# One column half of the array per head in a value product, and two pairs weighed behind each other

## The chip, the cores and the metric

The kernel runs on one core of a Trainium2 chip. The metric is the time on the device of one execution, in microseconds (us). The engines named below are TensorE (PE, the matrix engine; PEld are its weight loads), VectorE (DVE), ScalarE (ACT), GpSimd (POOL) and SyncE (SP, which issues the transfers). Each has a program of its own; they meet through semaphores.

## The reference

Windowed attention with a bias, then two feed-forward layers of the same form. The kernel must return `x` of the last line, in float32.

```python
# q, k, v: (2, 8, 768, 64); n_global = 8, n_local = 96
scores = q @ k.T / sqrt(64) + bias            # bias = -slope[head] * distance
scores = where(is_global | (0 <= rel < n_local), scores, -1e9)
a = exp(scores - max(scores));  a = a / (sum(a) + 1e-9)
x = (a @ v)  ->  (1536, 512)                  # heads side by side
x = (s * relu(x @ w_in)**2 + b) @ w_out       # w_in 512 x 2048, w_out 2048 x 512
x = relu(x @ w_in2)**2 @ w_out2
```

## The kernel before

**Tiling.** The 1536 tokens are 12 tiles of 128 (`tile`), six of each sequence, the two sequences in turn. The 8 heads are 4 pairs (`j`, 0 to 3); pair number `n` is 4 * tile + j, 48 in all. For a pair the 128 queries of a tile are scored against a window of 2 x 128 keys ("segments": the tile's own keys, and the ones before it with the global ones). Only in a window is attention kept: a program for the general case is there as well and isn't run with these sizes.

**Stages.** The first four tiles (16 pairs) and the scores of pair 16 are worked in the `lead`. After it comes the first feed-forward layer in three rounds `u` of 512 tokens, with 16 steps a round: a step `s` handles 128 of the 2048 hidden columns (`up`, then `down_hi` and `down_lo` of the step before). The work on the pairs of the coming tiles is laid beside the steps of rounds 0 and 1, one pair a step: step (u, g, j) scores pair n = 4 * (4 + 4u + g) + j. `rounds_with_attention` is this stage; it ends with the four first steps of round 2, of which only the very first still has a rest of a pair. The rest of round 2 and the second layer (`rounds_left`, `period`) hold no attention. The lead takes from 0 to about 41 us, the steps with a pair from 41 to 268 us.

**Numbers.** Products are made of float32 values split in a hi and a lo part of a shorter type (`F32R`), three matmuls each. The values' product is made in full float32, which the compiler turns into two matmul instructions ("passes") for each one in the text.

**A pair in a step, on TensorE** (`step`, line 790): `score_products` (line 547) into the bank `ps_s`; `weigh_scaled` (line 573) of the pair before, n - 1, into the bank `ps_b`; `up`; `down_hi`; `turn`, which calls `transpose_scaled` (line 563) and turns the probabilities of pair n into all four quarters of `ps_b`; `down_lo`. At the first step of a round after round 0 ("boundary") the order is: weigh, down of the step before, `up` with `turn` inside it.

`weigh_scaled` makes x transposed: the values are the weights (128 keys by the 2 x 64 columns of both heads), and the turned probabilities of both heads, 256 columns, stream through. Of the 128 x 256 result the two diagonal blocks of 64 x 128 are the two heads' x; the other half isn't read. `out_of_head` (line 367) picks a block.

**On the other engines.** ScalarE, in its `step` (line 994): a cast of `wout_hi`, `split_pair_hi` (line 944, two copies of 64 x 128 from `ps_b` into `x_hi`), the exponentials, a cast of the next `win_hi`, relu and square of the step's up product, and `copy_pt` (line 933), which copies the turned probabilities to `probs_t`, a buffer of two places (pair number modulo 2). VectorE (line 1457): `negated_scores`, `split_pair_lo` (line 1200, x minus its hi part, twice 64 x 128), `split_next` (the hi part of the next pair's q and k), `scale_probs`, `apply_gate`. GpSimd makes lo parts: of `win`, of k, of `wout`. The order on each engine is the order of the text, written by hand; each waits for the first instruction in its row.

**Semaphores at the place of the change.** `pt_ready` and `pt_copied` count turned and copied pairs, `pv_ready` weighed pairs, `xp_hi_done` and `xp_lo_done` the split parts of x. `turn` waits for `xp_lo_done`, since it overwrites `ps_b`. `load_values` of SyncE (line 408) waits until pair n - 4 is weighed (`pv_ready`), because the place of its values is used again; the loads of weights and of the next q and k stand behind it in SyncE's order.

Of the kernel before, what the change touches and what calls it, by code (L numbers as in the profile page):

```python
# [14 lines left out]
P = 128  # L15
# [8 lines left out]
def block_mixed_stack(nc, B, H, S, D, F, qk_in, v_in, w_in, sb_in, n_in, ident_in, out):  # L24
# [32 lines left out]
    with ExitStack() as ctx:  # L57
# [287 lines left out]
        def pair_work(u, g, j, attention):  # L345


            new = attention and u < L2 - 1 and not (u == 0 and is_first(g) and j == 0)
            pending = new or (attention and u == L2 - 1 and is_first(g) and j == 0)
            return new, pending, pending and is_first(g) and j == 0  # L350
# [12 lines left out]

        def x_of_head(x, tile, j, h):
            return xt_part(x, tile)[h * D:(h + 1) * D, j]

        def out_of_head(bank, h):
            return bank[h * D:(h + 1) * D, h * P:(h + 1) * P]

# [155 lines left out]
        def _(pe):  # L525
# [46 lines left out]

            def weigh_scaled(n, j, bank, v):

                pe.wait_ge(pt_copied, n + 1)
                for seg in range(2):
                    first = 2 * seg * VB + VB - D
                    last = nc.tensor.matmul(bank[:, 0:2 * P], v[:, first:first + 2 * D],  # L578
                                            probs_t[:, j % 2, 2 * seg * P:(2 * seg + 2) * P],
                                            start=(seg == 0), stop=(seg == 1))  # L580
                last.then_inc(pv_ready, 1)
# [35 lines left out]
            def up(u, s, g, j, attention=0, between=lambda: None):  # L617

                tokens = tokens_of(u)

                wait(pe, relu_done, s - 1)
                opens = is_first(g) and j == 0 and layer_of(u) == 0
                if opens:

                    if attention:
                        pe.wait_ge(xp_hi_done, 2 * HP * NG * u)
                    else:
                        pe.wait_ge(xt_hi_done, (tokens[0] + tokens[1]) // P)

                pe.wait_ge(win_hi_done, s + 1)  # L630
                o = ps_h[:, j % 2, 0:tokens[1]]
                for k in range(KC):
                    nc.tensor.matmul(o, win_hi[:, j % 2, k * P:(k + 1) * P], x_part(x_hi, k, tokens),  # L633
                                     start=(k == 0), stop=False)
                if opens:
                    if attention:
                        pe.wait_ge(xp_lo_done, 2 * HP * NG * u)
                    else:
                        pe.wait_ge(xt_lo_done, (tokens[0] + tokens[1]) // P)
                for k in range(KC):  # L640
                    nc.tensor.matmul(o, win_hi[:, j % 2, k * P:(k + 1) * P], x_part(x_lo, k, tokens),  # L641
                                     start=False, stop=False)
                between()
                pe.wait_ge(win_lo_done, s + 1)
                for k in range(KC):
                    last = nc.tensor.matmul(o, win_lo[:, j % 2, k * P:(k + 1) * P], x_part(x_hi, k, tokens),  # L646
                                            start=False, stop=(k == KC - 1))
                last.then_inc(h_ready, 1)
# [141 lines left out]
            def step(u, g, j, attention):  # L790
# [10 lines left out]
                if pending:  # L801
                    if isinstance(n, int) and n - 1 == LED:
                        pe.wait_ge(led_v_loaded[place(LED)], 16 * (LED // PLACES + 1))
                        weigh_scaled(LED, before_j, ps_b, led_values(LED))
                    else:
                        pe.wait_ge(v_loaded[before_j], 16 * (tile - LEAD + (1 if j > 1 else 0)))
                        weigh_scaled(n - 1, before_j, ps_b, values[:, before_j])

                def turn():
                    if new:  # L810
                        pe.wait_ge(xp_lo_done, 2 * scaled(n))
                        transpose_scaled(n, j, ps_b)
# [71 lines left out]
        def _(act):  # L884
# [58 lines left out]

            def split_pair_hi(n, tile, j, bank):
                act.wait_ge(pv_ready, n + 1)
                for h in range(2):
                    nc.scalar.copy(x_of_head(x_hi, tile, j, h), out_of_head(bank, h)).then_inc(xp_hi_done, 1)

# [45 lines left out]
            def step(u, g, j, attention):  # L994
# [8 lines left out]
                if pending:  # L1003
                    split_pair_hi(n - 1, tile - 1 if j == 0 else tile, (j - 1) % HP, ps_b)
                if new:
# [132 lines left out]
        def _(dve):  # L1138
# [60 lines left out]

            def split_pair_lo(n, tile, j, bank):  # L1200
                for h in range(2):
                    dve.wait_ge(xp_hi_done, 2 * scaled(n) + h + 1)
                    nc.vector.tensor_tensor(x_of_head(x_lo, tile, j, h), out_of_head(bank, h),
                                            x_of_head(x_hi, tile, j, h), ALU.subtract).then_inc(xp_lo_done, 1)

# [251 lines left out]
            def step(u, g, j, attention):  # L1457
# [10 lines left out]
                if pending:  # L1468
                    split_pair_lo(n - 1, tile - 1 if j == 0 else tile, (j - 1) % HP, ps_b)
                if new and not is_last_pair(u, g, j):  # L1470
# [263 lines left out]
```

## Time and profile before

| | |
|---|---|
| time, median of 3 runs | 616.73 us (616.61 to 616.75) |
| the profiled execution's own time | 616.41 us |
| its span, first to last instruction | 614.5 us |
| TensorE busy | 607.3 us (99%) |
| VectorE, ScalarE, GpSimd busy | 462.1, 395.2, 299.0 us |
| instructions | 11581 |

The span is what the profiler saw between the first and the last instruction; the execution's own time has 1.9 us around it. Busy times are sums over one engine's instructions. A matmul's length is recorded with its way through the array, so lengths of neighbours overlap; how fast they follow each other is read from their starts.

### The profile page before, as it was taken

What the parts mean: (1) busy time and instruction counts of PE and PEld (TensorE: products, weight loads), DVE (VectorE), ACT (ScalarE), POOL (GpSimd) and SP (SyncE); (2) the same over time, 40 slices, a digit from 0 to 9 for tenths busy, and PEclk for the clock granted to TensorE, in tenths of its full rate; (3) what the DMA queues carried; (4) which work ended last, traced back from release to release, by engine and by line L of the source; (5) the groups of instructions that cost most, each with busy time, mean ns of one, the idle gap of its engine ahead of it and who ended that gap; (6) DMA issues with size and microseconds to landing.
All of it is one profiled execution on the core that took longest, in us unless ns stands there. A gap on an engine that the chain in (4) does not pass through costs nothing.

```text
span 614.5 us, 11581 instructions
## 1 busy us (share of the span) xinstructions
PE 607.3 (99%) x3357; PEld 525.2 (85%) x3357; DVE 462.1 (75%) x994; ACT 395.2 (64%) x826; POOL 299.0 (49%) x227
## 2 busy tenths in 40 slices
PE   8999999999999999999999999999999999999997
PEld 6887888888888888888888898989899998989895
DVE  8778888888988788854965667667886668866664
ACT  5767766666767666663454467666685656866663
POOL 7236665555556666535655425443435252434341
PEclk9999999999999999999999999999999999999999
DMA  7977553222223221013332210000010000100001
GB/s 171 227 222 239 179 154 103 69 69 69 78 75 87 71 69 44 1 35 108 105 95 81 98 36 2 0 0 1 2 70 1 0 1 2 66 5 0 0 0 69
DMA packets 20047, 41.53 MB, mean 68 GB/s; under 512 B 3040, under 2 KB 9312, under 8 KB 20000
## 3 DMA queue, kind: packets, MB, share of 16 engines
q1 hardware_dynamic: 19424, 40.75, 22.9%
q8 instruction: 23, 0.38, 0.3%
q10 hardware_dynamic: 576, 0.20, 0.1%
q14 instruction: 24, 0.20, 0.1%
HBM read 37.80 MB, written 3.15 MB: 67 GB/s over the span
## 4 chain that ended last, share of the span: by engine, by line
PE 96%; DVE 2%; issue 1%; ACT 0%; POOL 0%; DVEq 0%; ACTq 0%; POOLq 0%
PE ps_y L669 14%; PE ps_y L661 14%; PE ps_y L663 14%; PE ps_h L633 7%; PE ps_h L641 7%; PE ps_h L646 7%; PE ps_b L578 4%; PE ps_h L860 4%; PE ps_h L859 4%; PE ps_h L858 4%; PE ps_b L569 2%; PE ps_s L860 2%; PE ps_s L859 2%; PE ps_s L858 2%; PE ps_y L605 1%; PE ps_s L558 1%
## 5 line engine op out<-in xcount | busy, mean ns | idle before, releaser
L661 PE MATMUL ps_y<-g_hi,wout_hi 128*128 128x512 f32 x384 | 150.2, 391 | 0.1
L663 PE MATMUL ps_y<-g_hi,wout_lo 128*128 128x512 f32 x384 | 149.9, 390 | 0.0
L669 PE MATMUL ps_y<-g_lo,wout_hi 128*128 128x512 f32 x384 | 106.1, 397 | 0.0
L1616 POOL TENSOR_TENSOR k_lo<-qk_raw,qk_hi 128x512 fp32r<-128x512 f32 x31 | 46.0, 1484 | 92.4 <-DVE qk_hi L1152 92.4
L1634 POOL TENSOR_TENSOR wout_lo<-w_raw,wout_hi 128x512 fp32r<-128x512 f32 x48 | 65.0, 1353 | 45.5 <-ACT wout_hi L1001 45.5
L661 PEld LDWEIGHTS ps_y<-g_hi,wout_hi 128*128 128x128 f32 x384 | 72.2, 188 | 15.0 <-issue 0.5
L663 PEld LDWEIGHTS ps_y<-g_hi,wout_lo 128*128 128x128 f32 x384 | 72.2, 188 | 14.3
L669 PEld LDWEIGHTS ps_y<-g_lo,wout_hi 128*128 128x128 f32 x384 | 69.9, 188 | 12.8
L1628 POOL TENSOR_TENSOR win_parts<-w_raw,win_parts 128x512 fp32r<-128x512 f32 x48 | 70.1, 1461 | 16.4 <-ACT win_parts L897 13.5
L1447 DVE TENSOR_SCALAR g_hi<-square,gate 128x512 fp32r<-128x512 f32 x48 | 32.9, 686 | 53.1 <-ACT square L1027 53.1
L1081 ACT ACTIVATE relu<-h_sums 128x512 f32<-128x512 f32 x48 | 30.4, 633 | 59.7 <-DVE h_sums L1512 57.4
L1512 DVE TENSOR_TENSOR h_sums<-ps_h,h_sums 128x512 f32<-128x512 f32 (+1 forms) x72 | 43.1, 598 | 32.6 <-PE ps_h L860 28.7
L1672 POOL TENSOR_TENSOR wp_lo<-w_raw,win_parts 128x512 fp32r<-128x512 f32 (+1 forms) x24 | 24.9, 1037 | 73.2 <-ACT win_parts L1035 73.2
L1672 POOL TENSOR_TENSOR wp_lo<-w_raw,wp_hi 128x512 fp32r<-128x512 f32 (+1 forms) x24 | 24.6, 1024 | 70.4 <-ACT wp_hi L1035 70.4
L633 PE MATMUL ps_h<-x_hi,win_parts 128*128 128x512 f32 x188 | 56.6, 422 | 0.0
L1451 DVE TENSOR_SCALAR g_f<-square,gate 128x512 f32<-128x512 f32 x48 | 55.1, 1148 | 0.0
L1509 DVE TENSOR_TENSOR g_lo<-square,g_hi 128x512 fp32r<-128x512 f32 x48 | 33.1, 690 | 26.9 <-ACT g_hi L1072 26.7
L1001 ACT CAST wout_hi<-w_raw 128x512 fp32r<-128x512 f32 (+1 forms) x48 | 29.8, 620 | 33.7 <-PE ps_y L669 30.6
L641 PE MATMUL ps_h<-x_lo,win_parts 128*128 128x512 f32 x188 | 50.6, 391 | 0.0
L646 PE MATMUL ps_h<-x_hi,win_parts 128*128 128x512 f32 x188 | 50.4, 390 | 0.0
L1023 ACT ACTIVATE relu<-ps_h 128x512 f32<-128x512 f32 x48 | 28.7, 599 | 23.8 <-PE ps_h L646 22.0
L641 PEld LDWEIGHTS ps_h<-x_lo,win_parts 128*128 128x128 f32 x188 | 35.3, 188 | 7.8
(191 smaller groups left out, 1514.6 us busy)
## 6 DMA issues: line engine op xcount, KB each, us to landing
w_raw<-w_in SPq DMA_DIRECT2D x32, 512.0 KB, 3.7
qk_raw<-qk_in SPq DMA_DIRECT2D x67, 192.0 KB, 3.3
values<-v_in SPq DMA_DIRECT2D x40, 132.0 KB, 2.1
out<-staged SPq DMA_DIRECT2D x12, 256.0 KB, 2.4
w_raw<-qk_in SPq DMA_DIRECT2D x4, 192.0 KB, 5.5
qk_raw<-qk_in SPq DMA_DIRECT2D x4, 128.0 KB, 3.3
w_raw<-qk_in SPq DMA_DIRECT2D x4, 128.0 KB, 2.7
values<-v_in SPq DMA_DIRECT2D x6, 66.0 KB, 2.4
```

Source lines behind the costliest of these rows:

```text
L633: nc.tensor.matmul(o, win_hi[:, j % 2, k * P:(k + 1) * P], x_part(x_hi, k, tokens), start=(k == 0), stop=False)
L641: nc.tensor.matmul(o, win_hi[:, j % 2, k * P:(k + 1) * P], x_part(x_lo, k, tokens), start=False, stop=False)
L646: last = nc.tensor.matmul(o, win_lo[:, j % 2, k * P:(k + 1) * P], x_part(x_hi, k, tokens), start=False, stop=(k == KC - 1))
L661: nc.tensor.matmul(ps_y[:, k, 0:n], wout_hi[:, j % 2, k * P:(k + 1) * P], g, start=bank_read is not None, stop=False)
L663: nc.tensor.matmul(ps_y[:, k, 0:n], wout_lo[:, j % 2, k * P:(k + 1) * P], g, start=False, stop=False)
L669: nc.tensor.matmul(ps_y[:, k, 0:n], wout_hi[:, j % 2, k * P:(k + 1) * P], g_lo[:, j % 2, 0:n], start=False, stop=stop).then_inc(down_done, 1)
L1451: nc.vector.tensor_scalar(g_f32[:, 0:size], squares, s_gate, b_gate, ALU.mult, ALU.add).then_inc(g_f32_done, 1)
L1512: nc.vector.tensor_tensor(out, products, others, ALU.add).then_inc(combined, 1)
L1616: nc.gpsimd.tensor_tensor(k_lo[:, slot], qk_raw[:, j, QC:], qk_hi[:, slot, QC:], ALU.subtract).then_inc(k_lo_done, 1)
L1628: nc.gpsimd.tensor_tensor(win_lo[:, j % 2], raw[:, 0:CT], win_hi[:, j % 2], ALU.subtract).then_inc(win_lo_done, 1)
L1634: nc.gpsimd.tensor_tensor(wout_lo[:, j % 2], raw[:, CT:], wout_hi[:, j % 2], ALU.subtract).then_inc(wout_lo_done, 1)
L1672: nc.gpsimd.tensor_tensor(part(wp_lo[slot], first, last), source, part(wp_hi[slot], first, last), ALU.subtract).then_inc(wp_lo_done, 1)
```

## The change

`weigh_scaled` makes four matmuls a pair in place of two: for each segment and each head, the 64 columns of that head's values as weights, that head's 128 columns of probabilities streaming. Head 0 writes the output partitions 0 to 63 and head 1 the partitions 64 to 127, both into the same 128 columns of `ps_b`; an even pair has columns 0 to 127 and an odd pair 128 to 255.

Pairs are weighed only at even steps j, the pair two back and then the pair before ("a couple"). One instruction of 128 x 256 takes the place of two of 64 x 128 a pair, in the hi split (ScalarE) and in the lo split (VectorE): once a couple. `turn` waits for the lo split at even steps only; at odd steps it waits until the copy of the pair before has read `ps_b`. The semaphores of the splits count couples.

```diff
-            pending = new or (attention and u == L2 - 1 and is_first(g) and j == 0)
+            pending = new and j % 2 == 0 or (attention and u == L2 - 1 and is_first(g) and j == 0)
...
-        def x_of_head(x, tile, j, h):
-            return xt_part(x, tile)[h * D:(h + 1) * D, j]
-
-        def out_of_head(bank, h):
-            return bank[h * D:(h + 1) * D, h * P:(h + 1) * P]
+        def out_of_head(bank, j, h):
+            return bank[h * D:(h + 1) * D, (j % 2) * P:(j % 2 + 1) * P]
+
+        def couples(tile, j):
+            return 2 * (tile - LEAD) + j // 2
+
+        def couple_part(x, tile, j):
+            return xt_part(x, tile - 1 if j == 0 else tile)[:, (j - 2) % HP:(j - 2) % HP + 2]
+
+        def couple_out(bank):
+            return bank[:, 0:2 * P].rearrange("p (k n) -> p k n", n=P)
...
-            def weigh_scaled(n, j, bank, v):
-                pe.wait_ge(pt_copied, n + 1)
+            def weigh_scaled(j, bank, v):
                 for seg in range(2):
-                    first = 2 * seg * VB + VB - D
-                    last = nc.tensor.matmul(bank[:, 0:2 * P], v[:, first:first + 2 * D],
-                                            probs_t[:, j % 2, 2 * seg * P:(2 * seg + 2) * P],
-                                            start=(seg == 0), stop=(seg == 1))
+                    for h in range(2):
+                        first = 2 * seg * VB + VB - D + h * D
+                        last = nc.tensor.matmul(out_of_head(bank, j, h), v[:, first:first + D],
+                                                probs_t[:, j % 2, (2 * seg + h) * P:(2 * seg + h + 1) * P],
+                                                start=(seg == 0), stop=(seg == 1))
                 last.then_inc(pv_ready, 1)
...
                 if pending:
-                    if isinstance(n, int) and n - 1 == LED:
-                        pe.wait_ge(led_v_loaded[place(LED)], 16 * (LED // PLACES + 1))
-                        weigh_scaled(LED, before_j, ps_b, led_values(LED))
-                    else:
-                        pe.wait_ge(v_loaded[before_j], 16 * (tile - LEAD + (1 if j > 1 else 0)))
-                        weigh_scaled(n - 1, before_j, ps_b, values[:, before_j])
+                    pe.wait_ge(pt_copied, n)
+                    for ago in (2, 1):
+                        c = (j - ago) % HP
+                        if isinstance(n, int) and n - ago == LED:
+                            pe.wait_ge(led_v_loaded[place(LED)], 16 * (LED // PLACES + 1))
+                            weigh_scaled(c, ps_b, led_values(LED))
+                        else:
+                            pe.wait_ge(v_loaded[c], 16 * (tile - LEAD + (1 if j and c else 0)))
+                            weigh_scaled(c, ps_b, values[:, c])
 
                 def turn():
                     if new:
-                        pe.wait_ge(xp_lo_done, 2 * scaled(n))
+                        if j % 2:
+                            pe.wait_ge(pt_copied, n)
+                        else:
+                            pe.wait_ge(xp_lo_done, couples(tile, j))
                         transpose_scaled(n, j, ps_b)
...
-            def split_pair_hi(n, tile, j, bank):
-                act.wait_ge(pv_ready, n + 1)
-                for h in range(2):
-                    nc.scalar.copy(x_of_head(x_hi, tile, j, h), out_of_head(bank, h)).then_inc(xp_hi_done, 1)
+            def split_couple_hi(n, tile, j, bank):
+                act.wait_ge(pv_ready, n)
+                nc.scalar.copy(couple_part(x_hi, tile, j), couple_out(bank)).then_inc(xp_hi_done, 1)
...
-            def split_pair_lo(n, tile, j, bank):
-                for h in range(2):
-                    dve.wait_ge(xp_hi_done, 2 * scaled(n) + h + 1)
-                    nc.vector.tensor_tensor(x_of_head(x_lo, tile, j, h), out_of_head(bank, h),
-                                            x_of_head(x_hi, tile, j, h), ALU.subtract).then_inc(xp_lo_done, 1)
+            def split_couple_lo(tile, j, bank):
+                dve.wait_ge(xp_hi_done, couples(tile, j))
+                nc.vector.tensor_tensor(couple_part(x_lo, tile, j), couple_out(bank), couple_part(x_hi, tile, j),
+                                        ALU.subtract).then_inc(xp_lo_done, 1)
```

The two waits at the opening of a round's `up` (lines 626 and 637) go from `2 * HP * NG * u` to `HP * NG * u // 2`, the same amount counted in couples.

## Rows read from the trace of the kernel before

**Rows 1.** The page, parts 1 and 2: TensorE's busy time and granted clock.
```profile
PE 607.3 (99%) x3357; PEld 525.2 (85%) x3357; DVE 462.1 (75%) x994; ACT 395.2 (64%) x826; POOL 299.0 (49%) x227
...
PEclk9999999999999999999999999999999999999999
```

**Rows 2.** The page, part 4: the chain that ended last, by line.
```profile
PE ps_y L669 14%; PE ps_y L661 14%; PE ps_y L663 14%; PE ps_h L633 7%; PE ps_h L641 7%; PE ps_h L646 7%; PE ps_b L578 4%; PE ps_h L860 4%; PE ps_h L859 4%; PE ps_h L858 4%; PE ps_b L569 2%; PE ps_s L860 2%; PE ps_s L859 2%; PE ps_s L858 2%; PE ps_y L605 1%; PE ps_s L558 1%
```

**Rows 3.** Waits of TensorE, whole span: total us, times, longest.
```profile
PE ps_b L569 <- DVE work L1197: 0.7, 1, 0.7
```

**Rows 4.** Timeline of TensorE, one step: start us, length us, line, count.
```profile
136.45 0.27 PE L558 MATMUL ps_s<-qk_hi 128*128 128x256 f32 x1
...
136.92 1.02 PE L578 MATMUL ps_b<-probs_t,values 128*128 128x256 f32 x4
...
137.60 1.28 PE L633 MATMUL ps_h<-x_hi,win_parts 128*128 128x512 f32 x4
...
140.53 0.39 PE L661 MATMUL ps_y<-g_hi,wout_hi 128*128 128x512 f32 x1
...
142.35 0.60 PE L569 MATMUL ps_b<-ident,work 128*128 128x128 f32 x4
...
143.71 0.28 PE L558 MATMUL ps_s<-qk_hi 128*128 128x256 f32 x1
```

**Rows 5.** Groups by form, TensorE: count, busy us, mean ns.
```profile
L578 PE MATMUL ps_b<-probs_t,values 128*128 128x256 f32 x128 | 32.9, 379 | 0.0
...
L578 PEld LDWEIGHTS ps_b<-probs_t,values 128*128 128x128 f32 x128 | 21.9, 189 | 2.0 <-issue 0.3
...
L558 PE MATMUL ps_s<-qk_hi 128*128 128x256 f32 x62 | 15.8, 278 | 0.0
...
L569 PE MATMUL ps_b<-ident,work 128*128 128x128 f32 x128 | 19.2, 272 | 0.7 <-DVE work L1197 0.7
```

**Rows 6.** Timeline in the lead: four matmuls behind a wait, and without one.
```profile
13.29 0.66 PE L605 MATMUL ps_y<-values,probs_t 128*128 128x66 f32 x4
...
14.51 0.56 PE L605 MATMUL ps_y<-values,probs_t 128*128 128x66 f32 x4
```

**Rows 7.** Timeline of VectorE and ScalarE in the same step.
```profile
137.65 0.42 DVE L1167 CUSTOM_DVE_ANT_0 work<-ps_s,tables 128x256 f32<-128x256 f32 x1
...
140.37 0.88 DVE L1197 TENSOR_SCALAR work<-ps_s,inverse 128x256 f32<-128x256 f32 x2
...
140.73 0.60 ACT L1023 ACTIVATE relu<-ps_h 128x512 f32<-128x512 f32 x1 [0.21 <-PE ps_h L646]
...
144.92 0.42 DVE L1167 CUSTOM_DVE_ANT_0 work<-ps_s,tables 128x256 f32<-128x256 f32 x1
```

**Rows 8.** Timeline, the first odd step of each round and later ones.
```profile
47.92 0.63 PE L569 MATMUL ps_b<-ident,work 128*128 128x128 f32 x4 [0.75 <-DVE work L1197]
...
51.41 0.41 DVE L1167 CUSTOM_DVE_ANT_0 work<-ps_s,tables 128x256 f32<-128x256 f32 x1
...
58.51 0.42 DVE L1167 CUSTOM_DVE_ANT_0 work<-ps_s,tables 128x256 f32<-128x256 f32 x1
...
165.67 0.28 PE L558 MATMUL ps_s<-qk_hi 128*128 128x256 f32 x1
...
167.62 0.41 DVE L1167 CUSTOM_DVE_ANT_0 work<-ps_s,tables 128x256 f32<-128x256 f32 x1
```

**Rows 9.** Lines 1451 and 1203 by themselves: min, median, max ns.
```profile
L1451 DVE TENSOR_SCALAR g_f<-square,gate x34: 535/1512/1524, 43.1 to 279.4; 128x512 f32<-128x512 f32 x34
...
L1203 DVE TENSOR_TENSOR x_lo<-ps_b,x_hi x64: 276/288/296, 45.0 to 269.2; 64x128 f32 x40, 64x128 fp32r<-64x128 f32 x24
```

**Rows 10.** Timeline of SyncE's issues, and the page's part 6 for weights.
```profile
42.64 0.34 SPq L411 DMA_DIRECT2D values<-v_in  x1
...
47.17 1.11 SPq L436 DMA_DIRECT2D qk_raw<-qk_in  x2
...
w_raw<-w_in SPq DMA_DIRECT2D x32, 512.0 KB, 3.7
```

More of the change, by code:

```diff
@@ L625, in up @@
                     if attention:
-                        pe.wait_ge(xp_hi_done, 2 * HP * NG * u)
+                        pe.wait_ge(xp_hi_done, HP * NG * u // 2)
                     else:
@@ L636, in up @@
                     if attention:
-                        pe.wait_ge(xp_lo_done, 2 * HP * NG * u)
+                        pe.wait_ge(xp_lo_done, HP * NG * u // 2)
                     else:
@@ L1003, in step @@
                 if pending:
-                    split_pair_hi(n - 1, tile - 1 if j == 0 else tile, (j - 1) % HP, ps_b)
+                    split_couple_hi(n, tile, j, ps_b)
                 if new:
@@ L1468, in step @@
                 if pending:
-                    split_pair_lo(n - 1, tile - 1 if j == 0 else tile, (j - 1) % HP, ps_b)
+                    split_couple_lo(tile, j, ps_b)
                 if new and not is_last_pair(u, g, j):
```

## The prediction

> **What bounds the kernel now.** I read the page's first two parts first: TensorE is busy for 607.3 of 614.5 us and its granted clock is full in all forty slices [rows 1]. The chain that ended last is then read by line: it is a chain of matmuls, and 4% of it is the value product of line 578, which this change rewrites [rows 2]. The waits of TensorE come third: after the warm-up and the lead only one of its waits has a size, 0.7 us for scaled probabilities [rows 3]. So in the 32 steps in which a pair of heads is worked beside the feed-forward layer, what TensorE no longer does is time won, as long as VectorE and ScalarE stay ahead. How far ahead they are is what the rest hangs on.
>
> One step in the middle, from the timeline [rows 4]: scores from 136.45, value product from 136.92, the up product from 137.60, the hi part of the down product from 140.53, the turning of the probabilities from 142.35, then the lo part, and the next scores at 143.71. A step is 7.26 us. (A group that follows the value product is recorded as starting while the last of it still runs, which is why its four take 1.28 instead of 1.07.) A matmul of 512 columns follows the one before at 0.227 us (the eight from 140.53 to 142.35), so the up product's twelve are 2.73. From 140.53 to 143.71 lie 1.82 hi part, 0.91 lo part and, left over, 0.45 turning. From 136.45 to 140.53 lie 0.47 scores, 2.73 up product and, left over, the value product: 0.88 us, four matmuls (two segments, each in two passes of float32) at 0.22 apiece. Without it a step is 6.38.
>
> **Part 1: the value product on TensorE.** Removed: 128 matmuls of 256 columns, four a pair [rows 5]; 32 pairs x 0.88 = 28.2 us (4.4% of the chain's 614.5, 27 us, says the same). Half of each is thrown away, since both heads' probabilities stream through both heads' values.
> Added: for a pair two heads x two segments x two passes = 8 matmuls of 128 columns against 64 columns of weights, 16 for the two pairs ("couple") of an even step, 16 couples in all. What one streams: a matmul's recorded length less its streaming is constant. The scores at one cycle a column last 278 for 256 columns (107 ns at 2.4 GHz) and so have some 171 fixed; the value product lasts 379, so 208 streaming for 256 columns; the turning matmul lasts 272 for 128, so 101 to 107 streaming [rows 5]. So a new one streams about 107 ns, half the old one.
> The question is whether the two heads' matmuls run at once, each in its own 64 columns. No row of before shows two matmuls side by side. The ends are: none overlap, 16 x 0.115 (the spacing of the scores and of the turning matmuls, four in 0.47 and 0.45) = 1.84 a couple, against 1.76 now; or all overlap, 8 x 0.115 = 0.92. Program order is head 0 pass 1, pass 2, head 1 pass 1, pass 2. If the issue is in order, a head's second pass must wait for its first, and each later pass runs beside the other head's: 9 slots of 107 ns, 0.96. I take 0.96: a difference in the columns and in the output partitions (0 to 63, 64 to 127) leaves nothing that the two share but the issue.
> The Trainium skill, "TensorEngine Tiling (Array Packing)", section Key Properties, says that different tiles can run weight loads and matmuls in parallel; by that alone the couple would be 0.92 to 0.96. The same section says that changing the tiling mode drains the engine. All rows of TensorE here are marked 128*128, so no row tests either sentence; the second one speaks against this change.
>
> **Part 2: going into the 64-column form and back.** Each couple has 64-column matmuls between scores and up product of full width: two changes. Nothing in the trace shows a change of form. Bounds: nothing (turning and ordinary matmuls follow each other without a gap: four turnings in 0.45 [rows 4]); or the whole fixed 0.171 us, because the next may not enter before the last has left, and then a weight load of 0.189 [rows 5] in full as well, 0.36. What a load costs where nothing covers it: the four matmuls of line 605 behind a wait took 0.66, and 0.56 without one [rows 6], so 0.10 at most (0.08 taken). I take 0.17 + 0.08 = 0.25 a change, 0.50 a couple, as a stop that is paid in full is a drain plus an uncovered load. Ends kept: 0 and 0.72 a couple.
> Sum on TensorE: 16 x (0.96 + 0.50) = 23.4 against 28.2: 4.8 us less. Odd steps shrink to 6.38, even ones grow to 7.84; a couple of steps goes from 14.53 to 14.22.
>
> **Part 3: what is late next.** VectorE and ScalarE run a ring from step to step. Negated scores start at 137.65, exponentials, a weight cast, relu at 140.73, square, gate and its lo part, next negated scores at 144.92 [rows 7]. Where TensorE doesn't hold it the ring takes 7.1 us: 51.41 to 58.51 [rows 8]. Its middle is relu start to next negated scores, 4.19; negated scores start to end of the scaling, 3.60 (137.65 to 140.37 + 0.88). From the end of an even step's up product, which relu waits for, TensorE has 1.82 + 0.45 + 0.91 + 0.47 + 2.73 + 1.82 = 8.2 us to the odd step's turning; the ring needs 0.2 + 4.19 + 3.60 + 0.1 = 8.1. So an odd turning is met with next to no slack, but met. Two things loosen the ring: the pair's lo split (two of 288 ns) is gone in odd steps, and in even ones one instruction of 256 columns takes its place (I estimate 0.41, from 64x128 at 0.288 and the 0.42 of the negated scores of 128x256), and everything behind it, GpSimd's subtractions too, starts up to 0.6 earlier; the gate's product at line 1451 takes 1.5 us beside GpSimd and 0.535 at its fastest [rows 9], so ending GpSimd's work 0.6 earlier gives up to 0.5 a step. I count nothing for it, for the ring isn't the bound by this sum.
> At two odd steps the ring lags by more. At the first (n = 17) the turning already waits 0.75 [rows 8]: the chain that it waits for goes back to the lead, and only 0.15 of it goes (one lo split ahead of the reciprocal). So of the 0.88 removed there 0.7 becomes a longer wait. In the second round's first odd step scores start at 165.67 and negated scores only at 167.62, 1.95 later [rows 8]; scaling is done at 5.6 behind the scores and the turning would be wanted at 5.0: 0.6 lost. Together 1.3.
> ScalarE: two copies of 0.26 a pair become one of 256 columns a couple; it waits for the same product and lies beside the up product; nothing. Wait of the turning for the lo split at even steps: several us before it. In the round's opening step the up product needs the last couple's hi and lo parts behind 2.7 us of down product: covered. Odd turnings now wait for the copy of the pair before, done a step earlier: nothing.
>
> **Part 4: loads.** SyncE waits for the weighing of the pair four back before it loads values, and weights and the next q and k queue behind. The most exposed is the first: values at 42.64, then five weight loads, then q and k at 47.17 [rows 10]. The pair they wait for is now weighed in the next step, so all move 7.3 us later: q and k land near 59, and are cast at 65.5 or so; the first weight chunk lands by 55 (3.7 us behind its issue [rows 10]), cast near 60. Covered, by 5 us at least. Later loads wait one step longer for even pairs and have two steps in hand: nothing. If the cover were gone, it would cost one landing, 3 to 5 us, once.
>
> **Sum.** 616.41 (the profiled execution; its span 614.5 and 1.9 around it) - 28.2 + 23.4 + 1.3 = 612.9. The profiled execution is 0.3 under the median of the runs, so as a median **613.2 us**, 0.6% faster.
>
> **Rivals.** (A) The changes of form cost nothing, or are hidden. For: transposing matmuls mix in without a gap. Against: a different cut of the array is more than an operand's flag. TensorE would save 28.2 - 15.4 = 12.8, less 1.3, and now the ring binds: 13.7 a couple on TensorE, 14.2 on the ring less what it gains by the earlier GpSimd (0.5 to 0.7). 604 to 609, say 606.5.
> (B) Slower: the 64-column matmuls don't overlap. The issue could be in order with each pass waiting for the one before, or float32's two cycles a column could need the path that the other head would use. Then a couple streams 1.84 and pays the two changes: 16 x (1.84 + 0.50) = 37.4, so 9.2 + 1.3 more: 627; with changes for nothing 29.4, 619. It decides once a couple's product with its changes exceeds (28.2 - 1.3) / 16 = 1.68 us. For it: no row shows overlap, and no matmul in the trace follows another sooner than 0.115, however little it streams (line 605's 66 columns, four in 0.66 - 0.17 [rows 6]); if that is the issue's own pace, 16 of them are 1.84 whatever runs beside.
> (C) Overlap, but a change costs 0.36 or somewhat more: 16 x (0.96 + 0.72 to 0.8) = 26.9 to 28.2; nothing gained: 616.5 to 618.
> (D) The gain of TensorE is real but the ring holds the odd turnings all along (slack 0.1 by my sum). It costs some 0.1 to 0.3 x 15: 614 to 617.
>
> **Chances.** Forecast 0.45 (its own range 609.5 to 615.4); A 0.17; B 0.20; C 0.08; D 0.10. What a measurement of this kernel can tell from no change is about 0.2%, 1.2 us either way. Faster: forecast, A, and a third of D, 0.64; the same: half of C, most of what is left of D, and B's cheap end, 0.13; slower 0.23. The range of 8 in 10: 604.5, in A's lower part, to 621, which takes in B with cheap changes and leaves out B in full.
>
> **What would show it.** The value product's rows marked with a tile of 64 columns, and pairs of them starting within some ns of each other; the span from the last score matmul to the first of the up product in an even step 1.46 long, from which both Part 1 and 2 are read. Odd steps of 6.4 and even of 7.8. The wait at n = 17 of 1.4 instead of 0.75, one of 0.6 near 170. VectorE's lo split x16. If the span is 2.3, B is right; if under 1.1, A; if odd turnings show waits for the scaling, D. Wrong altogether: waits for values or weights on ScalarE or TensorE between 50 and 70 us.

## The result, and the profile after

| | before | after |
|---|---|---|
| time, median | 616.74 us (616.61 to 616.84, 4 runs) | 609.47 us (609.36 to 609.59, 4 runs) |
| span of the profiled execution | 614.5 us | 607.5 us |

The ratio is 0.9884, 95% interval 0.9872 to 0.9896: 7.3 us, 1.2%, faster. I had forecast 3.5 us less, to 613.2. The direction came true, and the two halves of the array do run beside each other; but the gain was twice what I gave it, because sixteen couples cost TensorE 20.3 us and not 23.4.

The page after, parts 1, 2 and 4; they answer [rows 1, 2]:

```profile
PE 599.7 (99%) x3485; PEld 515.8 (85%) x3485; DVE 440.4 (72%) x946; ACT 381.6 (63%) x778; POOL 294.4 (48%) x227
...
PEclk9999999999999999999999999999999999999999
...
PE ps_y L676 14%; PE ps_y L668 14%; PE ps_y L670 14%; PE ps_h L640 7%; PE ps_h L648 7%; PE ps_h L653 7%; PE ps_h L873 4%; PE ps_h L872 4%; PE ps_h L871 4%; PE ps_b L585 3%; PE ps_b L576 2%; PE ps_s L873 2%; PE ps_s L872 2%; PE ps_s L871 2%; PE ps_y L612 1%; PE ps_s L565 1%
```

TensorE is 99% busy as before, at the full clock, and still the chain. Its busy time fell by 7.6 us, 607.3 to 599.7, and the value product (line 585 now) went from 4 to 3% of the chain. The busy time of TensorE in the stretch of the attention (start and end in us, length, busy with its count, granted clock, DMA share, GB/s):

```profile
41.00:275.00 234.00, 232.36 (x1311) 1.00 0.33 94
```

The count between 41 and 275 us is 1311 where the kernel before has 1151: 128 more matmuls for the values, and 32 of what follows the attention, which now fall into the stretch. Behind the attention nothing changed but the start: the first up product after the boundary at 273.88 in the kernel before is at 266.83 now, 7.05 us earlier, and the span is 7.0 shorter.

One couple of steps, the timeline of TensorE; it answers [rows 4]:

```profile
133.36 0.28 PE L565 MATMUL ps_s<-qk_hi 128*128 128x256 f32 x1
...
133.70 0.28 PE L567 MATMUL ps_s<-k_lo,qk_hi 128*128 128x256 f32 x1
133.91 1.09 PE L585 MATMUL ps_b<-probs_t,values 128*64 128x128 f32 x16
134.94 1.21 PE L640 MATMUL ps_h<-x_hi,win_parts 128*128 128x512 f32 x4
135.98 1.09 PE L648 MATMUL ps_h<-x_lo,win_parts 128*128 128x512 f32 x4
...
137.83 0.39 PE L668 MATMUL ps_y<-g_hi,wout_hi 128*128 128x512 f32 x1
...
141.02 0.27 PE L565 MATMUL ps_s<-qk_hi 128*128 128x256 f32 x1
...
146.04 0.60 PE L576 MATMUL ps_b<-ident,work 128*128 128x128 f32 x4
...
147.40 0.28 PE L565 MATMUL ps_s<-qk_hi 128*128 128x256 f32 x1
```

The even step is 133.36 to 141.02, 7.66 us, the odd one to 147.40, 6.38. A couple is 14.04 instead of 14.53. In the even step 4.47 us lie between the first score and the first of the down product; 0.47 are scores and 2.73 the up product, so the two weighings and all that they cost around them are 1.27. This was 2 x 0.88 before, and 1.46 in my forecast. The sixteen take 1.09 from the first start to the last end, and one of them lasts 0.28: (1.09 - 0.28) / 15 = 0.054 us from start to start in the mean. The turning matmuls of the kernel before, 272 ns each and four of them in 0.60 [rows 4, 5], follow each other at 0.11. The group of the up product is recorded from 134.94, but the next group follows 1.04 and not 0.92 behind it, so by that spacing it began near 135.06.

The mean hides how they start. The same timeline, up to 133.93, up to 134.10 and up to 134.20:

```profile
133.91 0.33 PE L585 MATMUL ps_b<-probs_t,values 128*64 128x128 f32 x2
...
133.91 0.44 PE L585 MATMUL ps_b<-probs_t,values 128*64 128x128 f32 x4
...
133.91 0.55 PE L585 MATMUL ps_b<-probs_t,values 128*64 128x128 f32 x6
```

Two start within 0.02 us of each other, as the forecast's sign had it. One that isn't the first lasts 0.27, so the second two start near 134.08 (134.35 - 0.27), 0.16 behind the first, and the third two 0.11 behind those. So a couple is eight slots of 0.11, 0.88 in all, with both halves at work in each.

The groups by form (count, busy us, mean ns of one); the first answers the value product's in [rows 5]:

```profile
L585 PE MATMUL ps_b<-probs_t,values 128*64 128x128 f32 x256 | 17.5, 279 | 0.0
...
L585 PEld LDWEIGHTS ps_b<-probs_t,values 128*64 128x64 f32 x256 | 13.6, 136 | 2.4 <-ACT probs_t L950 0.4
```

The tile is 128*64 now. A new matmul lasts 279 ns, like the score matmul of 256 columns, 107 ns streaming, as worked out from [rows 5].

The waits of TensorE for scaled probabilities, in total us, times, longest, answer [rows 3]:

```profile
PE ps_b L576 <- DVE work L1209: 1.6, 2, 1.4
```

The long one is at the first odd step, n = 17, in the timeline of TensorE; before it was 0.75 in [rows 8]:

```profile
47.73 0.63 PE L576 MATMUL ps_b<-ident,work 128*128 128x128 f32 x4 [1.41 <-DVE work L1209]
```

The second is in the second round, n = 33:

```profile
160.46 0.63 PE L576 MATMUL ps_b<-ident,work 128*128 128x128 f32 x4 [0.22 <-DVE work L1209]
```

SyncE's issue of the first values and of the q and k behind the weights, timeline; it answers [rows 10]:

```profile
50.37 0.34 SPq L418 DMA_DIRECT2D values<-v_in  x1
...
54.97 1.11 SPq L443 DMA_DIRECT2D qk_raw<-qk_in  x2
```

They went out 7.7 and 7.8 us later, and no engine waits for a load between 41 and 80 us.

And the ring of VectorE and ScalarE in the odd step, to be held against [rows 7, 9]:

```profile
142.07 0.42 DVE L1179 CUSTOM_DVE_ANT_0 work<-ps_s,tables 128x256 f32<-128x256 f32 x1
...
144.23 0.17 DVE L1205 RECIPROCAL inverse<-sums 128x2 f32<-128x2 f32 x1 [0.47 <-ACT sums L934]
...
144.43 0.88 DVE L1209 TENSOR_SCALAR work<-ps_s,inverse 128x256 f32<-128x256 f32 x2
...
146.13 1.29 POOL L1639 TENSOR_TENSOR win_parts<-w_raw,win_parts 128x512 fp32r<-128x512 f32 x1
146.19 1.51 DVE L1458 TENSOR_SCALAR g_hi<-square,gate 128x512 fp32r<-128x512 f32 x1 [0.89 <-ACT square L1039]
```

The scaling ends at 145.31, 0.73 before the turning at 146.04. GpSimd's last subtraction (line 1639) runs from 146.13 to 147.42, beside the gate's first product only; its second, at line 1462, takes 0.53. By itself (min, median, max ns):

```profile
L1462 DVE TENSOR_SCALAR g_f<-square,gate x34: 533/535/1518, 43.1 to 272.4; 128x512 f32<-128x512 f32 x34
```

In the kernel before the median was 1512.

### The profile page after: what moved, and what is told of

Same layout as the page of the kernel before. It is cut to its first block, busy times and chain, and to the rows that moved or that the text cites. A ratio compares the mean times of both kernels' runs of the same rounds, so it can differ in the third digit from the quotient of the medians.

```text
span 607.5 us, 11655 instructions
## 1 busy us (share of the span) xinstructions
PE 599.7 (99%) x3485; PEld 515.8 (85%) x3485; DVE 440.4 (72%) x946; ACT 381.6 (63%) x778; POOL 294.4 (48%) x227
## 4 chain that ended last, share of the span: by engine, by line
PE 94%; DVE 3%; issue 1%; ACT 1%; DVEq 0%; ACTq 0%
PE ps_y L676 14%; PE ps_y L668 14%; PE ps_y L670 14%; PE ps_h L640 7%; PE ps_h L648 7%; PE ps_h L653 7%; PE ps_h L873 4%; PE ps_h L872 4%; PE ps_h L871 4%; PE ps_b L585 3%; PE ps_b L576 2%; PE ps_s L873 2%; PE ps_s L872 2%; PE ps_s L871 2%; PE ps_y L612 1%; PE ps_s L565 1%
## 5 line engine op out<-in xcount | busy, mean ns | idle before, releaser
L1458 DVE TENSOR_SCALAR g_hi<-square,gate 128x512 fp32r<-128x512 f32 x48 | 50.5, 1053 | 63.1 <-ACT square L1039 63.1
L1639 POOL TENSOR_TENSOR win_parts<-w_raw,win_parts 128x512 fp32r<-128x512 f32 x48 | 66.0, 1376 | 15.8 <-ACT win_parts L910 13.5
L640 PE MATMUL ps_h<-x_hi,win_parts 128*128 128x512 f32 x188 | 52.5, 401 | 0.0
L653 PE MATMUL ps_h<-x_hi,win_parts 128*128 128x512 f32 x188 | 50.5, 390 | 0.0
L653 PEld LDWEIGHTS ps_h<-x_hi,win_parts 128*128 128x128 f32 x188 | 35.2, 188 | 7.5
```

The lines of the kernel that those rows point to most:

```text
L1458: nc.vector.tensor_scalar(g_hi[:, j % 2, 0:size], squares, s_gate, b_gate, ALU.mult, ALU.add).then_inc(g_hi_done, 1)
L1639: nc.gpsimd.tensor_tensor(win_lo[:, j % 2], raw[:, 0:CT], win_hi[:, j % 2], ALU.subtract).then_inc(win_lo_done, 1)
```

## The experiments

All times are medians, with the ratio to the kernel before, timed in the same call, and its 95% interval. The changed kernel is 609.47.

**1. The 64-column form alone.** In the kernel before:

```diff
                 for seg in range(2):
-                    first = 2 * seg * VB + VB - D
-                    last = nc.tensor.matmul(bank[:, 0:2 * P], v[:, first:first + 2 * D],
-                                            probs_t[:, j % 2, 2 * seg * P:(2 * seg + 2) * P],
+                    for h in range(2):
+                        first = 2 * seg * VB + VB - D + h * D
+                        last = nc.tensor.matmul(out_of_head(bank, h), v[:, first:first + D],
+                                                probs_t[:, j % 2, (2 * seg + h) * P:(2 * seg + h + 1) * P],
```

> The 64-column products alone: the kernel before with a pair weighed at every step, now in eight matmuls of 128 columns, each head in its own half; splits of x as before. Theory (the halves run beside each other in program order, and a change between the full and the 64-column form costs about 0.15 us): 5 slots of 0.107 and two changes, 0.84 us a pair instead of 0.88, 32 pairs: 615.4 us, that is 6 us slower than the changed kernel because the changes of form are paid 32 times and not 16. Rival (a change of form costs nothing, the 1.26 us that a couple takes with all around it is all product): 0.63 a pair, 608.7 us. A third reading (four slots a pair, so full overlap, and 0.15 a change): 0.73 a pair, 612 us.

Measured: 614.13 us, ratio 0.9958 (0.9942 to 0.9975), between the theory's 615.4 and the third reading's 612. Timeline of TensorE, one step:

```profile
135.51 0.27 PE L558 MATMUL ps_s<-qk_hi 128*128 128x256 f32 x1
...
136.06 0.66 PE L579 MATMUL ps_b<-probs_t,values 128*64 128x128 f32 x8
...
142.70 0.27 PE L558 MATMUL ps_s<-qk_hi 128*128 128x256 f32 x1
```

A step is 7.19 us, 0.81 of it for the weighing; the eight matmuls again start 0.054 apart in the mean, (0.66 - 0.28) / 7. So eight are 0.43 and the two changes 0.38. The rival, changes for nothing, is out: this kernel, with the same matmuls, is 4.7 us behind the changed one. By the steps it should be 16 x (2 x 7.19 - 14.04) = 5.4 us, of which 0.8 is had back at the waits for scaled probabilities, 0.8 in all and not 1.6: 4.6, against 4.7 measured.

**2. The couples alone.** In the changed kernel:

```diff
                 for seg in range(2):
-                    for h in range(2):
-                        first = 2 * seg * VB + VB - D + h * D
-                        last = nc.tensor.matmul(out_of_head(bank, j, h), v[:, first:first + D],
-                                                probs_t[:, j % 2, (2 * seg + h) * P:(2 * seg + h + 1) * P],
+                    first = 2 * seg * VB + VB - D
+                    last = nc.tensor.matmul(bank[:, 2 * (j % 2) * P:2 * (j % 2 + 1) * P], v[:, first:first + 2 * D],
+                                            probs_t[:, j % 2, 2 * seg * P:(2 * seg + 2) * P],
...
-                nc.scalar.copy(couple_part(x_hi, tile, j), couple_out(bank)).then_inc(xp_hi_done, 1)
+                for h in range(2):
+                    nc.scalar.copy(couple_part(x_hi, tile, j, h), couple_out(bank, h)).then_inc(xp_hi_done, 1)
...
+                for h in range(2):
+                    nc.vector.tensor_tensor(couple_part(x_lo, tile, j, h), couple_out(bank, h),
+                                            couple_part(x_hi, tile, j, h), ALU.subtract).then_inc(xp_lo_done, 1)
```

> The couples alone: two pairs weighed at every other step, but each by two full-width products of 256 columns as before, pair by pair into the two halves of the bank; two split instructions a couple of 64 x 256 on ScalarE and on VectorE. Theory (all the gain is TensorE's shorter product): TensorE does what it did before, and the wait at the first odd step grows by 0.7: 617.4 us. Rival (the gain comes from the fewer split instructions on ScalarE and VectorE, and from GpSimd starting earlier): 610 to 613 us.

Measured: 621.82 us, ratio 1.0084 (1.0067 to 1.01). The rival is out, but the theory is short by 4.4 us. Timeline of all engines in one odd and one even step:

```profile
135.63 0.88 DVE L1209 TENSOR_SCALAR work<-ps_s,inverse 128x256 f32<-128x256 f32 x2
...
136.57 0.66 PE L576 MATMUL ps_b<-ident,work 128*128 128x128 f32 x4
...
137.99 0.28 PE L565 MATMUL ps_s<-qk_hi 128*128 128x256 f32 x1
...
141.39 0.88 DVE L1215 TENSOR_TENSOR x_lo<-ps_b,x_hi 64x256 f32 x2 [0.63 <-ACT x_hi L959]
...
142.29 0.56 DVE L1164 CAST qk_hi<-qk_raw 128x768 fp32r<-128x768 f32 x1
...
144.54 1.46 DVE L1459 TENSOR_SCALAR g_hi<-square,gate 128x512 fp32r<-128x512 f32 x1
...
145.67 1.49 POOL L1640 TENSOR_TENSOR win_parts<-w_raw,win_parts 128x512 fp32r<-128x512 f32 x1
...
145.92 1.52 DVE L1463 TENSOR_SCALAR g_f<-square,gate 128x512 f32<-128x512 f32 x1
146.12 0.28 PE L565 MATMUL ps_s<-qk_hi 128*128 128x256 f32 x1
```

The waits for scaled probabilities in the stretch of the attention (total us, times, longest), of the turning's weight loads:

```profile
PEld ps_b L576 <- DVE work L1209: 5.2, 10, 0.6
```

From the odd step's first score at 131.28 (not shown) to the even step's at 137.99 are 6.71 us, not 6.38. The turning is held by the scaling: it starts at 136.57, 0.06 behind the scaling's end at 136.51, and its weight loads wait ten times, where the changed kernel has no such wait of a weight load. To 146.12, the next odd step, a couple takes 14.84 against 14.53. The even step shows why. Eight full products last until about 140.2 (line 584, not shown); VectorE's lo split waits for them and for ScalarE's copies and ends at 142.27, so that the cast of the next q and k starts at 142.29, 4.3 us behind the first score; in the changed kernel it starts at 136.02, 2.7 behind. Not all of that is the product: this kernel splits a couple in two instructions on each engine, and its lo split takes 0.88 where the changed kernel's one takes 0.42. GpSimd, which waits for it, then works beside both gate products, 1.46 and 1.52 us, where the changed kernel has 1.54 and 0.54. So the ring came late to the odd turnings: 0.31 x 15 = 4.7 us, with the 0.7 of n = 17 5.4, where 5.0 were measured (616.78 in this call). So my rival (D) is true of this kernel and not of the changed one.

**3. Both heads in one half.** In the changed kernel:

```diff
-                for seg in range(2):
-                    for h in range(2):
+                for h in range(2):
+                    for seg in range(2):
                         first = 2 * seg * VB + VB - D + h * D
-                        last = nc.tensor.matmul(out_of_head(bank, j, h), v[:, first:first + D],
+                        last = nc.tensor.matmul(bank[0:D, (2 * h + j % 2) * P:(2 * h + j % 2 + 1) * P], v[:, first:first + D],
```

> The changed kernel with both heads' products in the first 64 columns of the array (head 1 lands in other columns of the same partitions, so x of the odd heads is not computed). Theory (the gain is overlap of the halves): the sixteen matmuls follow each other at 0.115: 1.84 plus the two changes of 0.15 is 2.14 a couple instead of 1.26: 623.5 us. Rival (no overlap at all; a matmul with 64 columns of weights is simply faster, about 0.065 us each): 609.5 us, as the changed kernel.

Measured: 623.06 us, ratio 1.0103 (1.0086 to 1.012), the theory's 623.5. Timeline of TensorE:

```profile
138.59 0.28 PE L565 MATMUL ps_s<-qk_hi 128*128 128x256 f32 x1
...
139.15 1.96 PE L585 MATMUL ps_b<-probs_t,values 128*64 128x128 f32 x16
...
147.10 0.27 PE L565 MATMUL ps_s<-qk_hi 128*128 128x256 f32 x1
```

Sixteen matmuls with the same 64 columns of weights and 128 of probabilities: (1.96 - 0.28) / 15 = 0.112 apart instead of 0.054, and an even step of 8.51 us, 2.13 for the weighing. That shows the overlap: it is the other half, not the smaller matmul, that gives the gain. The order of the loops differs from the changed kernel's too, but it is that of experiment 4, which uses both halves and takes 0.058. The weight loads are the same in both kernels (64 columns, 137 and 136 ns), so the load by itself doesn't explain the difference.

**4. The order of the heads.** In the changed kernel:

```diff
-                for seg in range(2):
-                    for h in range(2):
+                for h in range(2):
+                    for seg in range(2):
```

> The changed kernel with the loops over head and segment exchanged: the four matmuls of head 0, then the four of head 1. Theory (issue in order, a half's next matmul waits for the one before it in that half): only at the three changes from one head to the other do two run beside each other, 13 slots of 0.107 instead of 9: 0.43 a couple more, 616.4 us. Rival (the engine lets the later half's matmuls pass those that wait): 609.5 us.

Measured: 609.81 us, ratio 0.9888 (0.9871 to 0.9904): 0.3 us more than the changed kernel, where the theory had 6.9. The sixteen in the timeline of TensorE:

```profile
134.30 1.15 PE L585 MATMUL ps_b<-probs_t,values 128*64 128x128 f32 x16
...
134.30 0.34 PE L585 MATMUL ps_b<-probs_t,values 128*64 128x128 f32 x2
```

1.15 instead of 1.09 from the first start to the last end, 0.058 apart in the mean. The second line is the timeline up to 134.33: two have started by then, though in the program's text the four of head 0 stand ahead of the first of head 1, and in experiment 3 matmuls of one half are 0.11 apart. So my model of the issue falls: four matmuls of one half in a row don't hold up the four of the other. By the recorded starts those of head 1 pass them from the first on. The rows don't name the head, so which matmul it is, and what lets it pass, isn't shown.

**5. The couple weighed twice.** In the changed kernel:

```diff
+                    for counts in (False, True):
-                    for ago in (2, 1):
+                        for ago in (2, 1):
...
-                last.then_inc(pv_ready, 1)
+                if counts:
+                    last.then_inc(pv_ready, 1)
```

> The changed kernel with each couple's sixteen matmuls run twice in a row, with no full-width matmul between (the second run overwrites with the same values). It prices the product without the changes of form. Theory (from the traces: 0.054 us a matmul when the halves take turns, 0.86 a couple, and 0.38 for the two changes): 16 x 0.86 = 13.8 us more, 623.3 us. Rival (nine slots of 0.107 a couple, 0.96, and the two changes are 0.28): 15.4 more, 624.9 us. A second rival (the changes cost next to nothing and the couple is 1.24): 19.8 more, 629.3 us.

Measured: 623.49 us, ratio 1.011 (1.0093 to 1.0127), the theory's 623.3. Timeline of TensorE, an even step:

```profile
123.97 0.28 PE L565 MATMUL ps_s<-qk_hi 128*128 128x256 f32 x1
...
124.53 1.97 PE L585 MATMUL ps_b<-probs_t,values 128*64 128x128 f32 x32
...
132.51 0.27 PE L565 MATMUL ps_s<-qk_hi 128*128 128x256 f32 x1
```

The even step is 8.54 us instead of 7.66: 0.88 for the second couple. What the first costs beyond that, 1.27 - 0.88 = 0.39, are the two changes. So the matmuls and the changes are each measured by themselves.

**6 and 7. How much room the ring has.** In the changed kernel, with two and with four instructions (c below 2 or 4):

```diff
                 if pending:
                     split_couple_lo(tile, j, ps_b)
+                elif new:
+                    for c in range(2):
+                        nc.vector.tensor_tensor(x_rows[0:D, c * P:(c + 1) * P], bias_all[0:D, 0, 0:P],
+                                                bias_all[0:D, 0, P:2 * P], ALU.subtract)
```

> The changed kernel with two idle subtractions of 64 x 128 on VectorE in each odd step, where the kernel before had its lo split (about 0.5 us, behind the negated scores). It undoes what the change freed on VectorE, and with it the earlier start of GpSimd. Theory (odd turnings have 0.7 us of slack, as the trace of the changed kernel shows): 609.5 us, nothing lost, and the gate's second product at line 1462 back from 0.54 to up to 1.5 us. Rival (the freed time on VectorE is what let TensorE have its gain, as my forecast of a slack of 0.1 would have it): 0.3 to 0.5 an odd step, 614 to 617 us.

> The same with four idle subtractions (about 1.1 us) in each odd step. Theory: the scaling is 0.6 later directly and the next gate up to 0.5 later through GpSimd, so the slack of 0.7 is used up or just overrun: 609.5 to 614 us, with waits of TensorE for the scaling at odd turnings. If the ring has much more room than 0.7, nothing: 609.5 us.

Measured: two, 609.89 us, ratio 0.989 (0.9874 to 0.9907), 0.4 more than the changed kernel; four, 611.28 us, ratio 0.9912 (0.9896 to 0.9929), 1.8 more. With two the rival of 614 to 617 is out, but the test is a mild one. In an odd step of the middle the two take 0.48, and VectorE had 0.47 to spare there, in which it waited for ScalarE's sums ahead of the reciprocal (144.23 in the changed kernel); its scaling ends 0.72 before the turning, as in the changed kernel. The second gate product is long again in that odd step (1.52 at 146.96, not shown), but its median stays at 545 ns. The 0.4 lost are at n = 33, which now waits 0.63 and not 0.22. Four take more than the lo split did, here in an odd step and in the kernel before:

```profile
143.96 0.89 DVE L1483 TENSOR_TENSOR x_rows<-tables 64x128 f32<-64x128 f32 x4
...
138.48 0.61 DVE L1203 TENSOR_TENSOR x_lo<-ps_b,x_hi 64x128 f32 x2
```

With four the ring begins to bind. Its second gate product by itself:

```profile
L1462 DVE TENSOR_SCALAR g_f<-square,gate x34: 536/1508/1526, 43.3 to 274.4; 128x512 f32<-128x512 f32 x34
```

The median is 1508 ns as in the kernel before. And who waits for whom in the stretch of the attention (total us, times, longest):

```profile
PE ps_b L576 <- DVE work L1209: 2.8, 2, 1.8
...
PEld ps_b L576 <- DVE work L1209: 2.4, 9, 0.4
```

So VectorE was given back one and a half times what it lost in odd steps with the lo split, and 1.8 of the 7.3 us went with it. The relief isn't the gain; it is some of the room that the gain needs.

**8. Four pairs at once.** In the changed kernel, the core of it:

```diff
-            pending = new and j % 2 == 0 or (attention and u == L2 - 1 and is_first(g) and j == 0)
+            pending = attention and j == 0 and (new or u == L2 - 1 and is_first(g))
...
+        def turned(j):
+            return probs_t[:, j] if j < 2 else flat(values, HP * VC + (j - 2) * 4 * P, 4 * P)
...
-                    for ago in (2, 1):
+                    for c in range(HP):
+                        pe.wait_ge(v_loaded[c], 16 * (tile - LEAD))
+                        weigh_scaled(c, ps_b, values[:, c])
```

> A further step in the direction of the change: four pairs are weighed behind each other at every fourth step, one split instruction of 128 x 512 for all four (behind the exponentials on ScalarE and behind the scaling on VectorE), four places for turned probabilities, values loaded four pairs later. TensorE pays 8 x 2 changes of form in place of 16 x 2: 8 x 0.38 = 3.0 us less, which alone gives 606.5 us. Theory (the ring over VectorE and ScalarE takes 6.8 us in a step without a product, and TensorE only 6.4): three such steps in a row are held up, 0.2 to 0.5 a tile and some 1 us in the first steps of the two rounds, so that most is given back: 608 to 609.5 us, with waits of TensorE for line 1209's scaling in each group of four. Rival (the ring has room): 606.5 us and no such waits.

Measured: 606.83 us, ratio 0.9841 (0.9825 to 0.9858): the fastest kernel of this study, 2.6 us below the changed one, and the rival's 606.5. My theory of the ring fell again on the same side. Its waits for scaled probabilities:

```profile
PE ps_b L584 <- DVE work L1213: 1.8, 3, 1.4
```

0.2 us more than in the changed kernel, at n = 17, 33 and 34, and none in the middle. The third short step in a row, in the timeline:

```profile
142.71 0.88 DVE L1213 TENSOR_SCALAR work<-ps_s,inverse 128x256 f32<-128x256 f32 x2
...
143.85 0.60 PE L584 MATMUL ps_b<-ident,work 128*128 128x128 f32 x4
```

The scaling ends at 143.59 and the turning starts at 143.85: 0.26 between them. In experiment 2 a turning that was held started 0.06 behind its scaling, so some 0.2 is room. The order of the splits was changed too (behind the exponentials and behind the scaling), so how much room the order gives isn't told apart here.

## Why the prediction was wrong in size

The step that failed is the term for what is added on TensorE: 16 couples at 0.96 for the matmuls and 0.50 for the changes of form, 23.4 us. They measured 0.88 and 0.39, 20.3 us. So the result lies just below the 609.5 to 615.4 of my own range. What was removed was right: 128 matmuls at 0.22, 0.88 a pair. The steps, one by one:

- **Part 1, the overlap of the halves: right; its size: too dear.** I had 9 slots of 107 ns, 0.96 a couple, from an issue in order. It is 0.88 (experiment 5), eight slots of 0.11 with two starts in each; there is no ninth, and the order hardly matters (experiment 4). That is even below the 0.92 that I had set as the end where all overlap, from a spacing of 0.115. 16 x 0.08 = 1.3 us of the error.
- **Part 2, the changes of form: mis-sized.** I took 0.25 each, 0.50 a couple, as a full pipeline stop plus an uncovered load; it is 0.38 to 0.39 (experiments 1 and 5). 16 x 0.11 = 1.8 us of the error. From the trace, the first of the sixteen starts 0.09 later than another score would have (133.91 against 133.70 + 0.115), and the second two come 0.05 later than the spacing of those behind them, so the way in has about 0.14 and what is left, some 0.25, is on the way back. The Trainium skill, in "TensorEngine Tiling (Array Packing)", section Key Properties, says that a change of tiling mode drains the engine. The trace agrees with this much: there is a price, and it is paid per change and not per matmul, 0.38 with eight matmuls between (experiment 1) and 0.39 with sixteen; that it is a drain no run shows. The same section says that different tiles can run matmuls in parallel, and the trace agrees, with 0.054 against 0.112 in experiment 3.
- **Part 3, the waits at the first odd steps: one right, one misread.** At n = 17 the wait is 1.41, forecast 1.4. In the second round I took the rows at 165.67 and 167.62 in [rows 8] for its first odd step; they are those of n = 34, an even step, whose turning comes late enough. The first odd one is n = 33, whose scores are at 158.24 and negated scores at 159.00, and its wait is 0.22 instead of 0.6. 0.4 us of the error. The timeline of the kernel before at this place, which I should have read:

```profile
158.24 0.28 PE L558 MATMUL ps_s<-qk_hi 128*128 128x256 f32 x1
...
159.00 0.42 DVE L1167 CUSTOM_DVE_ANT_0 work<-ps_s,tables 128x256 f32<-128x256 f32 x1 [0.96 <-issue]
```

- **Part 3, the ring: right in that it doesn't bind, wrong in its slack.** I had 0.1 and it is 0.73. The negated scores to the end of the scaling take 3.24 us in the odd step (142.07 to 145.31) where I carried over 3.60 from [rows 7]: there the reciprocal stood behind the lo split and the casts on VectorE, and with the split gone it waits for ScalarE's sums instead (the 0.47 at 144.23). From relu (138.03 in ScalarE's timeline, not shown) to the next negated scores it is 4.04 instead of 4.19. Some 0.06 of the 0.73 are not room, as experiment 2 shows. The time that the gate loses beside GpSimd, of which I hoped to have back up to 0.5, moved more than it shrank: the gate's second product fell from a median of 1512 to 535 ns, but the first rose from 713 to 1542. The lo split of a couple, estimated at 0.41, takes 0.425.
- **Part 4, the loads: right.** 7.7 us later, nothing waits.

1.3 + 1.8 + 0.4 = 3.5 us, and the profiled execution took 609.36 us where my sum for it was 612.9. With the measured terms the sum is 616.4 - 28.2 + 16 x (0.88 + 0.39) + 0.9 = 609.4. No error made up for another here: all three were on the side of too dear.

Rival (B), no overlap, would have been 623 (experiment 3) and not 627, for its matmuls, its changes and the waits all cost less than it had assumed. Rival (A), changes for nothing, had 606.5, 3 us too low: it left out 6 us of changes and put in their place a bound by the ring that the trace doesn't show. Rival (C), 0.36 or more a change, is out with about 0.2. Rival (D) was wrong for this kernel, but it is what happens when only the couples are made (experiment 2).

## What to carry to other kernels

Two products that each fill half of the array's columns and half of the output partitions ran beside each other here, and the order of their instructions hardly mattered; where half of a full-width result was thrown away, this halved the time of its matmuls, 0.88 to 0.44 us a pair. Entering and leaving the half-width form cost some 0.4 us, so gather such products until the stay is long against that: 0.38 of 0.81 us was overhead with one pair, 0.39 of 1.27 with two. An engine off the chain still needs its room checked after the chain has become shorter: the same couples with full-width products and twice the split instructions came late by 0.3 us every two steps.

## What the hardware showed that I had not expected

- Matmuls with 64 columns of weights started two at a time, within 0.02 us of each other, and the next two 0.11 later: 0.054 us a matmul in the mean. In the program's text their halves took turns two by two; with four by four it was 0.058, and in one half alone 0.112.
- Going in cost about 0.14 us in the timeline and coming back some 0.25; 0.39 together by the doubled couple.
- The same VectorE product of 128 x 512 (the gate's second) took 0.53 or 1.51 us. The long ones ran beside a subtraction of GpSimd, and some short ones did too. Which of the two gate products was long went with where that subtraction fell: in the kernel before mostly the second, in the changed one mostly the first.
